# Four orders for the first attention group, and weight pieces loaded into the place of their low parts

**Trace summary.** How to read it: one execution, slowest core, us unless ns; L and a number is a source line. 1 busy time by engine, 2 the same in 40 slices (tenths; PEclk the granted TensorE clock), 3 DMA queues, 4 the chain that set the end, 5 groups by cost and what they waited for, 6 DMA issues and landing times.

```text
span 1044.5 us, 19077 instructions
## 1 busy us (share of the span) xinstructions
PE 996.7 (95%) x7125; PEld 944.5 (90%) x7125; DVE 547.5 (52%) x980; ACT 393.3 (38%) x883; POOL 102.4 (10%) x122
## 2 busy tenths in 40 slices
PE   3598999999999999999999999999999999999998
PEld 2487999999899999999999999999999999999997
DVE  4768877576685766857746545223233233143211
ACT  2344444444444445444455534222222232132111
POOL 5223411000110002200001121000000000000000
PEclk9778999999999999999999999999999999999999
DMA  8033432101320113201122431100100100100000
GB/s 216 9 105 101 115 86 47 42 19 42 88 47 16 44 42 83 47 17 47 48 84 72 132 103 41 61 1 1 61 0 0 60 0 0 60 0 0 31 1 31
DMA packets 98800, 52.19 MB, mean 50 GB/s; under 512 B 60564, under 2 KB 92840, under 8 KB 98728
## 3 DMA queue, kind: packets, MB, share of 16 engines
q1 hardware_dynamic: 93952, 49.99, 17.1%
q10 hardware_dynamic: 4776, 1.19, 0.5%
HBM read 41.72 MB, written 9.44 MB: 49 GB/s over the span
## 4 chain that ended last, share of the span: by engine, by line
PE 89%; DVE 7%; issue 2%; ACT 1%; ACTq 1%; DVEq 0%
PE banks L1139 29%; PE banks L1070 18%; PE banks L1056 17%; PE banks L1154 14%; PE banks L1010 2%; PE banks L1037 2%; PE banks L1021 2%; PE banks L999 1%; PE banks L1025 1%; DVE pos L858 1%; PE banks L1042 1%; PE banks L1013 1%; DVE sm L805 1%; DVE g1lo L865 1%; DVE sm L817 0%
## 5 line engine op out<-in xcount | busy, mean ns | idle before, releaser
L899 DVE TENSOR_TENSOR g<-banks,silu 128x384 f32<-128x384 f32 x72 | 40.1, 557 | 238.2 <-ACT silu L701 238.2
L1139 PE MATMUL banks<-xnhi,W_back 128*128 128x384 f32 x528 | 141.8, 338 | 0.0
L1139 PE MATMUL banks<-xnhi,W_front 128*128 128x384 f32 x528 | 138.4, 335 | 0.0
L701 ACT ACTIVATE silu<-banks 128x384 f32<-128x384 f32 x72 | 35.4, 492 | 260.8 <-PE banks L1139 260.8
L1070 PE MATMUL banks<-g1hi,W_front 128*128 128x288 f32 x512 | 118.1, 306 | 0.0
L1056 PE MATMUL banks<-xhi,W_front 128*128 128x288 f32 x512 | 117.4, 308 | 0.0
L858 DVE SCALAR_TENSOR_TENSOR pos<-neg,coef,pos 128x288 f32<-128x288 f32 x128 | 73.1, 571 | 82.3 <-ACT neg L664 80.9
L1070 PE MATMUL banks<-g1hi,W_back 128*128 128x288 f32 x512 | 113.6, 302 | 0.5 <-DVE g1lo L865 0.5
L1056 PE MATMUL banks<-xhi,W_back 128*128 128x288 f32 x512 | 113.0, 298 | 0.0
L663 ACT ACTIVATE pos<-banks 128x288 f32<-128x288 f32 x128 | 52.2, 408 | 154.5 <-PE banks L1056 154.3
L1139 PEld LDWEIGHTS banks<-xnhi,W_back 128*128 128x128 f32 x528 | 95.9, 188 | 1.8
(11 more groups left out here) (148 smaller groups left out, 1930.5 us busy)
## 6 DMA issues: line engine op xcount, KB each, us to landing
stage<-in_moe_w_out_dram SPq DMA_DIRECT2D x26, 256.0 KB, 3.0
x_scratch<-xbuf SPq DMA_DIRECT2D x8, 576.0 KB, 3.3
xn<-x_scratch SPq DMA_DIRECT2D x6, 768.0 KB, 4.7
out_dram<-ysb SPq DMA_DIRECT2D x18, 256.0 KB, 2.1
vwin<-in_v_dram SPq DMA_DIRECT2D x90, 51.0 KB
q_tok<-in_q_dram SPq DMA_DIRECT2D x58, 72.0 KB, 2.0
v<-in_v_dram SPq DMA_DIRECT2D x26, 144.0 KB
stage<-in_moe_w_in_dram SPq DMA_DIRECT2D x14, 256.0 KB, 2.8
```

Source lines behind the costliest of these rows:

```text
L701: act.activation(silu[:, c % 2, :], gate_b[c % 2][:, 0:TB2], ACT.Silu).then_inc(s_silu, 1)
L899: dve.tensor_tensor(g2[:, c % 2, :], val_b[c % 2][:, 0:TB2], silu[:, c % 2, :], ALU.mult).then_inc(s_g2, 1)
L1139: last = pe.matmul(bank[:, 0:TB2], w, x[:, t, :], start=(t + j == 0), stop=(t == KT - 1 and j == 2))
```

**Starting point.**

| | us |
|---|---|
| median of 3 runs | 1045.68 (1041.91 to 1047.33) |
| profiled execution | 1046.33, span 1044.5 |
| PE busy | 996.7 (95%) |
| DVE busy | 547.5 (52%) |
| ACT busy | 393.3 (38%) |
| POOL busy | 102.4 (10%) |
| chain that ended last | PE 89%, DVE 7%, issue 2%, ACT 1% |

**Computes.**

```python
# q, k, v: (4, 8, 576, 64) f32; attention, then two MLPs on the 2304 tokens of 512
q_d, k_d, v_d = (z.reshape(B, H, 144, 4, D).mean(axis=3) for z in (q, k, v))
out_up = np.repeat(sm_attn(q_d, k_d, v_d), 4, axis=2)          # softmax over 144 averaged keys
mask = np.abs(pos[:, None] - pos[None, :]) < 4
out_local = softmax(where(mask, scale * q @ k.T, -1e9)) @ v     # 7 keys around each query
x = (out_up + out_local).transpose(0, 2, 1, 3).reshape(2304, 512)
# both softmaxes: exp(s - max) / (sum + 1e-9)
h = x @ w_in                                                    # 512 -> 2048
x = (np.maximum(h, 0.0) + alpha * np.minimum(h, 0.0)) @ w_out   # 2048 -> 512
xn = x / np.sqrt(np.mean(x * x, -1, keepdims=True) + 1e-6) * rms_g
g = xn @ w_gate                                                 # 512 -> 1536
out = (g / (1 + np.exp(-g)) * (xn @ w_val)) @ w_out2            # 1536 -> 512
```

**Modification.** The front gets an order of its own on each engine (`FIRST_PE`, `FIRST_ACT`, `FIRST_DVE`); X is the split of one pair's output into high and low part, H and L the split of a piece, K the transpose of the coefficients. In the front the exponentials take the maximum as their bias and leave their sums in `sums` themselves: two activations for P and six for E instead of one each, and no subtraction of the maximum and no summing on VectorE. Weight pieces are loaded into the place of their own low part instead of a ring, which also moves three odd pieces out of the front; ScalarE rounds all pieces, GpSimd only subtracts the odd ones. In block 0 ScalarE rounds pieces 2c+1 and 2c+6 in chunk c.

```diff
-    RING, RING_FIRST, EARLY = 4, 8, 6
-    W_FRONT = Q1 // 2
+    W_FRONT, LOADS = 20, 16
+    EARLY = (0, 2, 4)
+    SPLIT_IN_CHUNK = [[n for n in (2 * c + 1, 2 * c + 6) if n < Q1] for c in range(C1)]
+    HI_ORDER = list(EARLY) + [n for chunk in SPLIT_IN_CHUNK for n in chunk] + list(range(Q1, Q1 + Q2))
     FILLS = (3, 1)
-    FIRST_STEPS = ("A0 B0 A1 P0 E0 B1 A2 F0 P1 E1 C0 B2 A3 F1 D0 P2 E2 C1 B3 F2 D1 P3 E3 C2 F3 D2 C3 D3")
+    FIRST_PE = "A0 A1 K0 B0 A2 B1 A3 B2 C0 B3 D0 C1 D1 C2 D2 C3 D3"
+    FIRST_ACT = ("A0 A1 K0 A2 P0 E0 A3 P1 E1 C0 H0 P2 E2 D0 C1 X0 H2 P3 E3 D1 C2 X1 H4 D2 C3 X2 D3 X3")
+    FIRST_DVE = "A0 A1 B0 A2 B1 F0 A3 B2 F1 B3 D0 F2 X0 L0 F3 D1 L2 X1 D2 L4 X2 D3 X3"
...
-    PIECES_AFTER = {("F", 1): (0, 1), ("F", 2): (2, 3), ("F", 3): (4, 5)}
-    PIECE0, PER_CHUNK1, PER_CHUNK2 = 1, 1, 2.2
+    PIECE0, PER_CHUNK1, PER_CHUNK2 = 3, 1, 2.2
...
-        stage = sb("stage", [P, RING, PIECE])
+        loaded = ExitStack()
+        W_raw = sb("W_raw", [P, Q1, 2, PIECE], f32, loaded)
+        loaded.close()
         W_front = sb("W_front", [P, W_FRONT, 2, PIECE], f32r)
...
         part0 = ExitStack()
-        stage_first = sb("stage_first", [P, RING_FIRST - RING, PIECE], f32, part0)
...
         def wait_piece(eng, n):
-            i, _ = ring_slot(n)
-            eng.wait_ge(s_stage_in[i], 16 * (1 if n < RING_FIRST else (n - RING_FIRST) // RING + 2))
-        def wait_back(eng, n):
-            if n in (W_FRONT, W_FRONT + 1):
-                drained(eng, 0, 0, "D", G - 1)
-                for lo in s_wlo:
-                    eng.wait_ge(lo, RING_FIRST // 2)
+            eng.wait_ge(s_w_in[n % LOADS], 16 * (n // LOADS + 1))
+        def wait_hi(eng, n):
+            eng.wait_ge(s_whi, HI_ORDER.index(n) + 1)
+        def wraw(i):
+            return W_raw[:, i, 1, :] if i < Q1 else Wtail_raw[:, i - Q1, 1, :]
...
+                if n >= LOADS:
+                    wait_piece(sp, n - LOADS)
                 if n < Q1:
                     c, src = n // 2, (w_in, w_leaky)[n % 2]
+                    if n == W_FRONT:
+                        drained(sp, 0, 0, "D", G - 1)
                 else:
-                    c, src = (n - Q1) // 3, (w_gate, w_val, w_out)[(n - Q1) % 3]
+                    c, src = i // 3, (w_gate, w_val, w_out)[i % 3]
+                    if i < Q1:
+                        sp.wait_ge((s_h, s_g_used)[i % 2], C1 * (NB1 - 1) + i // 2 + 1 + BEGUN)
+                    else:
+                        drained(sp, B - 1, 1, "D", G - 1)
+                dst = wraw(i)
...
+                sp.dma_start(dst, src).then_inc(s_w_in[n % LOADS], 16)
...
-                    if pieces and s % 2 == 1:
-                        for n in range(EARLY + RING + s - 1, EARLY + RING + s + 1):
+                    if pieces:
+                        for n in range(W_FRONT + 2 * s, W_FRONT + 2 * s + 2):
                             if n < Q1:
                                 load_piece(n)
...
             load_piece(0)
-            load_piece(1)
             load_v4(0, 2)
             load_v(0, 0, 2)
             load_piece(2)
-            load_piece(3)
             load_v4(0, 3)
             load_v(0, 0, 3)
-            for n in range(4, RING_FIRST):
-                load_piece(n)
+            load_piece(4)
+            for n in range(W_FRONT):
+                if n not in EARLY:
+                    load_piece(n)
             load_q(0, 1, 0)
             load_v(0, 1, 0)
             load_v(0, 1, 1)
-            for n in range(RING_FIRST, EARLY + RING):
-                load_piece(n)
             block1(0, 0, (0, 1), pieces=True)
...
-            for n in range(Q1, Q1 + RING):
-                load_piece(n)
             store_block1(B - 1, 0)
             load_block2(0)
-            for c, pieces in enumerate(LAST_PIECES):
-                if c == C1:
+            for i in range(Q2):
+                if i == Q1 - 3:
                     store_block1(B - 1, 1)
                     load_block2(1)
-                for n in pieces:
-                    if n + RING < Q1 + Q2:
-                        load_piece(n + RING)
+                load_piece(Q1 + i)
...
             def piece_lo(n):
                 i = n if n < Q1 else n - Q1
-                if rounded_by_pool(n):
-                    wait_piece(pool, n)
-                    pool.tensor_copy(wpiece(i, 0), ring_slot(n)[1]).then_inc(s_whi_pool, 1)
-                    pool.wait_ge(s_whi_pool, rounded(n, True))
-                else:
-                    pool.wait_ge(s_whi, rounded(n, False))
-                pool.tensor_tensor(wpiece(i, 1), ring_slot(n)[1], wpiece(i, 0).bitcast(f32), ALU.subtract
+                wait_hi(pool, n)
+                pool.tensor_tensor(wpiece(i, 1), wraw(i), wpiece(i, 0).bitcast(f32), ALU.subtract
                                    ).then_inc(s_wlo[1], 1)
             def v_sums(b, p):
...
             mask_half(0)
             for p in range(G):
                 v_sums(0, p)
-                if p > 0:
-                    piece_lo(2 * p - 1)
             pool.memset(ones[:, :], 1.0).then_inc(s_consts, 1)
-            pool.memset(eps6[:, :], 1.0e-6).then_inc(s_consts, 1)
             mask_half(1)
-            for n in range(EARLY + 1, Q1, 2):
-                wait_back(pool, n)
+            for n in range(1, Q1, 2):
...
             def piece_hi(n):
                 wait_piece(act, n)
                 i = n if n < Q1 else n - Q1
-                if n >= Q1:
-                    if i < Q1:
-                        act.wait_ge((s_h, s_g_used)[i % 2], C1 * (NB1 - 1) + i // 2 + 1 + BEGUN)
-                    elif i == Q1:
-                        drained(act, B - 1, 1, "D", G - 1)
-                act.activation(wpiece(i, 0), ring_slot(n)[1], ACT.Copy).then_inc(s_whi, 1)
+                act.activation(wpiece(i, 0), wraw(i), ACT.Copy).then_inc(s_whi, 1)
+            def first_softmax(kind, p):
+                sm, buf = probs_of(0, 0, p)
+                if kind == "P":
+                    act.wait_ge(s_dmax, p + 1)
+                    for e in range(2):
+                        last = act.activation(sm[:, e, LOCAL:SCORES], sm[:, e, LOCAL:SCORES], ACT.Exp,
+                                              bias=negmaxd[:, buf, e:e + 1], scale=1.0 / FACTOR ** 2,
+                                              accum_out=sums[:, buf, e, WH:WH + 1])
+                    last.then_inc(s_expd, 1)
+                if kind == "E":
+                    act.wait_ge(s_max, p + 1)
+                    for e in range(2):
+                        for w in range(WH):
+                            own = sm[:, e, w * KW:(w + 1) * KW]
+                            last = act.activation(own, own, ACT.Exp, bias=negmax[:, buf, e, w:w + 1],
+                                                  accum_out=sums[:, buf, e, w:w + 1])
+                    last.then_inc(s_exp, 1)
...
+            def split_pair(b, half, t):
+                drained(act, b, half, "D", t)
+                act.activation(xhi[:, t, :], xbuf[:, t, :], ACT.Copy).then_inc(s_xhi, 1)
...
-                    if pieces and 2 * c + EARLY < Q1:
-                        wait_back(act, 2 * c + EARLY)
-                        piece_hi(2 * c + EARLY)
+                    if pieces:
+                        for n in SPLIT_IN_CHUNK[c]:
+                            piece_hi(n)
...
+            act.wait_ge(s_eps, 1)
+            act.activation(eps_out[:, :], eps6[:, :], ACT.Exp).then_inc(s_eps, 1)
+            for kind, p, j in first_order(FIRST_ACT):
+                if kind == "K":
                     coefficients()
-                for n in PIECES_AFTER.get((kind, p), ()):
-                    if n % 2 == 0:
-                        piece_hi(n)
-            split_x(0, 0)
+                elif kind == "H":
+                    piece_hi(p)
+                elif kind == "X":
+                    split_pair(0, 0, p)
+                elif kind in "PE":
+                    first_softmax(kind, p)
+                else:
+                    attention(0, 0, kind, p, j)
...
+            def normalise(n, sums, local, down):
+                dve.tensor_scalar(sums, sums, 1.0e-9, None, ALU.add).then_inc(s_guard, 1)
+                dve.wait_ge(s_guard, n + 1)
+                dve.reciprocal(rsum[:, :, :], sums).then_inc(s_rsum, 1)
+                dve.wait_ge(s_rsum, n + 1)
+                dve.tensor_tensor(local, local,
+                                  rsum[:, :, 0:WH].unsqueeze(3).to_broadcast([QW, 2, WH, KW]), ALU.mult
+                                  ).then_inc(s_prob, 1)
+                dve.tensor_tensor(down, down, rsum[:, :, WH:WH + 1].to_broadcast([QW, 2, SD]), ALU.mult
+                                  ).then_inc(s_prob, 1)
+            def first_softmax(kind, p):
+                sm, buf = probs_of(0, 0, p)
+                local = sm[:, :, 0:LOCAL].rearrange("p e (w k) -> p e w k", k=KW)
+                down = sm[:, :, LOCAL:SCORES]
+                if kind == "B":
```

(172 more changed lines are left out.)

1 line of the change is left out of this document (removed).

**Effect.** Faster: a run takes 1.4% less time than it did.

The kernel after takes 1029.68 us (median of 4 runs, 1029.16 to 1030.53); the kernel before took 1044.18 us in the same four rounds (1041.91 to 1047.33) and 1044.33 us (median of thirteen other runs) in the later comparison. The ratio is 0.986, 95% interval 0.983 to 0.989: 14.5 us faster. The prediction said 1031.5 us, 1025 to 1039.

The account below looks back on a forecast made before the run. The prediction took VectorE to bound the unhidden front and PE the rest, which does not change. A front gain of 17 us less 3 us given back made 14 us, so 1031.5 us, range 1025 to 1039.

Parts of the forecast that it names:

- Less vector work: Front: dropping maximum subtraction and sums from VectorE saves about 2.2 us per pair of heads, 9 us for four pairs.
- ScalarE's price: Front: ScalarE runs eight small exponentials per pair instead of two, but was busy only 2.39 and 2.80 us of ten.
- Orders of their own: Front: softmax steps of one pair issued while ScalarE serves another cut VectorE's idle time, 8 to 9 us more.
- the addition of the two: Front: less vector work and better ordering together start block 0 near 42 us, 17 us earlier.
- Loads of the next attention behind twenty pieces: Start of block 0: 5 MB queued before the next attention loads land about when it starts, which can cost 1 us.
- Block 0, allowed at 2 us: Block 0: ScalarE rounds two pieces per chunk and VectorE waits for the second one, a loss of 2 us.
- The way to the slower side: Block 0: late pieces and ScalarE's two roundings holding VectorE in 16 chunks give back some 19 us, time 1048 us.
- The gain in the front: Front, up to block 0's first matmul: a shorter, better ordered vector stream gains 17 us.
- the loss behind it: Start of block 0 and its chunks: 3 us given back, 1 us for queued loads and 2 us for ScalarE's roundings.

**Why the prediction was right, and where its sum was off.**

The main cause of the 14.5 us is the front: while the first 288 tokens' attention runs there is no MLP work to hide it, and its length is set by VectorE's work plus the time VectorE waits for others. The first matmul of the first MLP block moved from 59.15 to 43.90 us, 15.25 us, and nothing behind it gave a share of that back worth naming (the block itself went from 74.97 to 75.42 us). Two parts of the change made the front shorter, and both are shown by putting them back alone: with the old softmax the kernel took 1036.8 us, with the common order 1037.0 us, against 1029.7 us for the whole change. With both put back it took 1045.6 us against 1044.3 us for the kernel before, so the loading of weight pieces into the place of their low parts gained nothing by itself. It made VectorE's way from its first operation to the block 1.1 us shorter, but that first operation came 1.2 us later.

**Less vector work, estimated at 9 us: the size was right, the way it counts was not whole.** Under the common order the new exponentials took 8.7 us of busy time off VectorE (32.22 to 23.51 us) and moved the start of block 0 by 8.3 us. Under the separate orders they took off 8.1 us and moved it by only 6.0 us, because VectorE's idle time grew by 2.1 us. Most of that is one wait of 1.6 us for the last pair's exponentials, which the same orders with the old softmax do not have. A pair's exponentials with the reads of their sums take ScalarE 3.1 us instead of two operations of 0.44 and 0.71 us. The prediction named ScalarE's price but took it as free.

**Orders of their own, estimated at 8 to 9 us: the size was right, the reason only in part.** With the old softmax kept, they moved the start by 9.3 us (59.21 to 49.87 us); with the new one by 7.05 us. They cut VectorE's idle time in the front from about 17 us to between 6 and 8 us. The prediction expected this from softmax steps issued while ScalarE serves another pair. What went is mostly another wait: in the common order VectorE stood 10.7 us for TensorE's scores of the pairs that it had just averaged, and with the orders of their own 1.2 us. Its waits for ScalarE at the outputs went from 4.8 to 1.5 us, but 1.8 us for ScalarE's rounded outputs came in.

**The step that was mis-sized is the addition of the two, 17 us.** Each alone is worth 8.3 and 9.3 us, 17.6 us together, but both at once moved the start by 15.3 us (by the whole times, 8.6 and 8.8 us alone and 15.9 us together). With the better orders ScalarE's longer exponentials hold VectorE back more: the wait for them is 1.6 us, and 0.8 us in the common order.

Block 0 was expected near 42 us, from 9.6 us of start, 28 us of vector work and so some 4.4 us of idle time. It came at 43.9 us: 10.7 us of start, 26.1 us of work and 7.2 us of idle time. The later start was not in the prediction, and all kernels with the new loading have it, so it is no part of the missing 2.3 us of the addition. VectorE's first operation came at 10.68 us instead of 9.62 us, because the key loads' issue held ScalarE until 8.22 us instead of 7.24 us while the loads moved 169 GB/s instead of 204. TensorE's transposes of the third pair also waited 0.81 us for queries, until 14.68 us. Placing the front's tiles 16 KB lower left 170 GB/s, giving the value windows their old tiles 168 GB/s; the cause of the slower loads is not known.

**Loads of the next attention behind twenty pieces, allowed at 1 us: cost nothing.** The next query load was issued at 36.46 us, and its transposes at 43.48 us waited for the last output of the front, not for the load. The pieces moved at 322 GB/s between 30 and 40 us, well above the 204 that the estimate took. The margin is small: with the value windows in their old tiles the same transposes did wait for the query load, until 43.22 us, with the block starting at 43.78 us.

**Block 0, allowed at 2 us: right in outcome and wrong in what is inside.** The block grew by 0.45 us, but with ScalarE rounding VectorE's piece ahead of GpSimd's it took 70.85 us and the kernel 1025.3 us. So the order of the two roundings costs 4.6 us there, hidden by about 4 us that the block otherwise gained on the kernel before (74.97 to 70.85 us). Of these 4.1 us, 3.2 are TensorE's idle time (5.4 us before, 2.2 us swapped) and 0.9 are the same 580 matmuls being busy for a shorter time, at a mean granted clock of 0.98 instead of 0.92. That the idle time went with GpSimd's rounding and the ring's waits is likely and not shown. Only half of the cost of the order was foreseen. VectorE waits 0.58 us for the second rounding, as argued, and the delay also puts its subtraction beside GpSimd's: 1.37 us median instead of 0.69 us. How the 4.6 us divide between the two was not measured. The Trainium skill's page "SBUF — State Buffer", section "SBUF: two separate sides", says that VectorE and GpSimd share one pair of ports as an exclusive lock, held for a whole instruction by whichever starts first, and that a VectorE operation with two inputs in SBUF takes part in it against a GpSimd operation that reads SBUF. By that rule, the trace agrees: GpSimd's subtraction runs from 86.78 to 88.06 us, and VectorE's, started at 87.25 us, ends at 88.60 us, 0.54 us after GpSimd let go.

**The way to the slower side**, ScalarE holding VectorE back by 1.2 us in each of 16 chunks, priced at 19 us. The mechanism is real but smaller: over the block VectorE lost 5.2 us in nine waits and 6.0 us in longer subtractions, and of these 11.2 us TensorE's matmuls cover more than half: 4.6 us reached the end.

That the forecast gain of 14 us came so near the measured 14.5 is in part luck. The gain in the front was put 1.75 us too high and the loss behind it 2.55 us too high, and the two errors cancel for the most part; 1.5 us of the distance from 1031.5 to 1029.7 us is the kernel before, which the prediction had at 1045.7 us and the four rounds at 1044.2.

**What to carry to other kernels.**

In a stretch that nothing hides, count the limiting engine's work and its idle time apart. Here work taken off it counted nearly in full (8.3 of 8.7 us) under the old order and less (6.0 of 8.1 us) under the better one, where the engine that took over part of the work made it wait; so gains from the two are not simply added. The engine's own order of steps was worth 9.3 us beside 32 us of its work, mostly because it no longer stood idle while TensorE made the scores of the pair at hand. Where ScalarE feeds both VectorE and GpSimd, try serving VectorE first: here half a microsecond of lateness went with a subtraction of twice the length.
